# A fused FFT, expert and channel-mix kernel: expert rows and channel-mix output transposed by VectorE

### What does this kernel compute?

```python
# x: (4, 3072, 256) float32
X = np.fft.fft(np.fft.fft(x, axis=1), axis=2).real          # 12288 tokens of 256
# mixture of experts: E=8, F=1024, one expert per token
logits = normalized(X) @ normalized(emb).T / tau
e, gate = argmax(logits), softmax(logits)[e]
y[mask] = gate * (np.maximum(X[mask] @ w1[e], 0) @ w2[e])
# channel mix, prev = y shifted by one token within its sequence
xk = mu_k * y + (1 - mu_k) * prev
xr = mu_r * y + (1 - mu_r) * prev
k = np.maximum(xk @ w_k, 0)                                 # 256 -> 1024
out = sigmoid(xr @ w_r) * ((k * k) @ w_v)                   # 1024 -> 256
```

### What does the change do?

In the expert stage the rows are loaded in four stripes of 64 features, so that VectorE's 32x32 block transpose turns them into feature by token. A `rows_t` on VectorE at the head of its step replaces TensorE's `rows_in`. Gate and row number no longer come with the rows: `load_meta` loads them by themselves, one buffer for each of the first 18 blocks and two shared ones after that; there it waits until the scatter that read the buffer is done. The row number is stored as an integer. Rows of block i+2 are issued ahead of the weights of block i+2. In the channel mix receptance and value are computed feature by token, with the weights stationary and 512 tokens moving; VectorE multiplies each half in PSUM with the sigmoid and transposes it into the output tile, which is stored in four stripes. The output features of `w_v` and `w_r`, and the input features of `w1`, are reordered to suit, on the host.

```diff
@@ -247,7 +247,8 @@
         ht = part("ht", [2, FC, BT], F32R)
         assert at[0] <= xg_at
         at[0] = xg_at
-        xg = [part(f"xg{n}", [HB, ROW]) for n in range(2)]
+        xg = [part(f"xg{n}", [BT // Q, DC, Q]) for n in range(2)]
+        xgf = part("xgf", [DC, BT])
         xgt = part("xgt", [2, DC, BT], F32R)
         assert at[0] <= yo_at
         yo = [part(f"yo{n}", [HB, D]) for n in range(2)]
...
@@ -268,8 +269,9 @@
         relu = [part(f"relu{n}", [TC]) for n in range(2)]
         k2f = [part(f"k2f{n}", [TC]) for n in range(2)]
         k_split = part("k_split", [2, FC, TC], F32R)
-        sig = part("sig", [J, D])
-        yc = [part(f"yc{n}", [J, D]) for n in range(2)]
+        sig = part("sig", [DC, TC])
+        yt = part("yt", [DC, TC])
+        yc = [part(f"yc{n}", [TC // Q, DC, Q]) for n in range(2)]
         assert at[0] <= cw_at
 
         def split_views(a):
...
@@ -326,11 +328,15 @@
         w_high = sem("w_high")
         w_low = sem("w_low")
         w_in = [sem(f"w_in{n}") for n in range(2)]
-        m_meta = sem("m_meta")
         s_pad = sem("s_pad")
         s_half = sem("s_half")
         gathered = [sem(f"gathered{n}") for n in range(2)]
-        m_xtr = sem("m_xtr")
+        m_xf = sem("m_xf")
+        meta_in = [sem(f"meta_in{n}") for n in range(2)]
+
+        def meta_of(i, s):
+
+            return meta[i] if isinstance(i, int) and i < LEAD else meta[LEAD + (s - LEAD) % 2]
         m_xt = sem("m_xt")
         m_up = sem("m_up")
         m_xh = sem("m_xh")
...
@@ -354,12 +360,13 @@
         c_r = sem("c_r")
         c_v = sem("c_v")
         c_sig = sem("c_sig")
+        c_yt = sem("c_yt")
         c_y = sem("c_y")
         c_out = [sem(f"c_out{n}") for n in range(2)]
 
         block = ctx.enter_context(nc.Block())
 
-        TILE_IN = 16 * (2 * P // Q)
+        TILE_IN, TILE_OUT = 16 * (2 * P // Q), 16 * (P // Q)
 
         def wait(eng, s, n):
...
@@ -421,8 +428,18 @@
             def load_rows(i, s):
 
                 r = sp.value_load(row_of[0:1, bass.ds(i, 1)], min_val=0, max_val=E * CAPR)
-                sp.dma_start(xg[s].rearrange("p j c -> p (j c)"),
-                             rows[bass.ds(r, BT), :].rearrange("(p j) c -> p (j c)", j=HB)).then_inc(gathered[s], 16)
+                for a in range(P // Q):
+                    sp.dma_start(xg[s][a * Q:(a + 1) * Q].rearrange("i t c f -> i t (c f)"),
+                                 rows[bass.ds(r, BT), a * DC * Q:(a + 1) * DC * Q].rearrange("(t i) f -> i t f", i=Q)
+                                 ).then_inc(gathered[s], 16)
+
+            def load_meta(i, s):
+
+                r = sp.value_load(row_of[0:1, bass.ds(i, 1)], min_val=0, max_val=E * CAPR)
+                if i >= LEAD + 2:
+                    sp.wait_ge(scattered[s], i // 2 * (16 * HB))
+                sp.dma_start(meta_of(i, s)[:], rows[bass.ds(r, BT), D:ROW].rearrange("(j p) c -> p j c", j=HB)
+                             ).then_inc(meta_in[s], 16)
 
             sp.dma_start(f1[:], tab["c_f1"]).then_inc(s_f1, 16)
             x0 = x[0].rearrange("(p g) d -> p g d", g=G)
...
@@ -468,6 +485,7 @@
                 sp.wait_ge(rows_out[b], 16 * N2)
             load_rows(0, 0)
             load_rows(1, 1)
+            load_meta(0, 0)
             load_w(1, 1)
 
             def load_tails():
...
@@ -480,10 +498,13 @@
 
             def m_step(i, s):
                 if i + 2 < NB:
+                    sp.wait_ge(m_xf, i + 1)
+                    load_rows(i + 2, s)
+                if i + 1 < NB:
+                    load_meta(i + 1, 1 - s)
+                if i + 2 < NB:
                     sp.wait_ge(w_low, (i + 1) * WP)
                     load_w(i + 2, s)
-                    sp.wait_ge(m_meta, i + 1)
-                    load_rows(i + 2, s)
 
             for i in range(NB):
                 if i == C_SPLIT_AT[0] - 3:
...
@@ -534,7 +556,7 @@
             for t in range(NT - 2, NT):
                 step(t, t % 2)
             for n in range(2):
-                sp.wait_ge(c_out[n], 16 * NT // 2)
+                sp.wait_ge(c_out[n], TILE_OUT * NT // 2)
 
 
         @block.tensor
...
@@ -583,14 +605,6 @@
                 for n, (i, k) in enumerate(((0, 0), (0, 1), (1, 0))):
                     ins = mm(o, a(i), b_(k), start=first_ and n == 0, stop=last_ and n == 2)
                 return ins
-
-            def rows_in(i, s):
-                pe.wait_ge(gathered[s], 16 * (i // 2 + 1))
-                wait(pe, m_xt, i)
-                for c in range(DC):
-                    for j in range(HB):
-                        last = tp(ps[:, 6, c * BT + j * P:c * BT + (j + 1) * P], xg[s][:, j, c * P:(c + 1) * P], ident[:])
-                last.then_inc(m_xtr, 1)
 
             pe.wait_ge(s_zero, 1)
             for n in range(WARM):
...
@@ -663,8 +677,6 @@
                         feature_dft(st)
                     if 0 <= st - 1 < NK:
                         sequence_dft(st - 1)
-                    if b == B - 1 and st == NK - 1:
-                        rows_in(0, 0)
 
 
             for n in range(2):
...
@@ -700,8 +712,6 @@
 
             def m_step(i, s):
                 up(i, s)
-                if not isinstance(i, int) or i + 1 < NB:
-                    rows_in(i + 1, 1 - s)
                 if isinstance(i, int) and i == 1:
                     rank_a(B - 1)
                 if isinstance(i, int) and i == 2:
...
@@ -725,20 +735,19 @@
                     last.then_inc(c_k, 1)
                 pe.wait_ge(c_xs, t * 2 + 2)
                 wait(pe, c_sig, t)
-                for j in range(J):
-                    for c in range(DC):
-                        last = mm3(ps[:, 4 + j // 2, (j % 2) * D:(j % 2 + 1) * D],
-                                   lambda i: x_split[:, i, 1, c, j * P:(j + 1) * P],
-                                   lambda k: wr[k][:, c, :], c == 0, c == DC - 1)
+                for c in range(DC):
+                    for kc in range(DC):
+                        last = mm3(ps[:, 4 + c, :], lambda i: wr[i][:, kc, c * P:(c + 1) * P],
+                                   lambda k: x_split[:, k, 1, kc, :], kc == 0, kc == DC - 1)
                 last.then_inc(c_r, 1)
-                pe.wait_ge(c_kl, (t + 1) * FC)
-                wait(pe, c_y, t)
-                for j in range(J):
+                for c in range(DC):
+                    wait(pe, c_yt, t * DC + (c + 1 - DC))
                     for f in range(FC):
-                        last = mm3(ps[:, 6 + j // 2, (j % 2) * D:(j % 2 + 1) * D],
-                                   lambda i: k_split[:, i, f, j * P:(j + 1) * P],
-                                   lambda k: wv[k][:, f, :], f == 0, f == FC - 1)
-                last.then_inc(c_v, 1)
+                        if c == 0:
+                            pe.wait_ge(c_kl, t * FC + (f + 1))
+                        last = mm3(ps[:, 6 + c, :], lambda i: wv[i][:, f, c * P:(c + 1) * P],
+                                   lambda k: k_split[:, k, f, :], f == 0, f == FC - 1)
+                    last.then_inc(c_v, 1)
 
             for t in range(2):
                 c_step(t, t)
...
@@ -787,8 +796,8 @@
                 copy(tot.rearrange("p h c -> p (h c)"), ps[0:TH * E, 7, 0:2 * P]).then_inc(d_totc, 1)
 
             def rows_a(i):
-                act.wait_ge(m_xtr, i + 1)
-                copy(xgt[:, 0, :, :].rearrange("p c t -> p (c t)"), ps[:, 6, :]).then_inc(m_xh, 1)
+                act.wait_ge(m_xf, i + 1)
+                copy(xgt[:, 0, :, :], xgf[:]).then_inc(m_xh, 1)
 
             def squares(b, k2):
...
@@ -844,10 +853,10 @@
             def result(i, s, j):
                 act.wait_ge(m_down, i * HB + (j + 1))
                 if j == 0:
-                    act.wait_ge(m_meta, i + 1)
+                    act.wait_ge(meta_in[s], 16 * (i // 2 + 1))
                     wait(act, scattered[s], i // 2 * (16 * HB))
                 ins = nc.scalar.activation(yo[s][:, j, :], ps[:, 4 + j, 0:D], ACT.Copy,
-                                           scale=gates[s][:, j:j + 1])
+                                           scale=meta_of(i, s)[:, j, 0:1])
                 ins.then_inc(m_y, 1)
 
             def m_step(i, s):
...
@@ -900,7 +909,7 @@
 
             def high_k(t, f):
                 if f == 0:
-                    wait(act, c_v, t)
+                    wait(act, c_v, t * DC)
                 act.wait_ge(c_k2, t * FC + (f + 1))
                 copy(k_split[:, 0, f, :], k2f[f % 2][:]).then_inc(c_kh, 1)
...
@@ -915,9 +924,8 @@
                 if not isinstance(t, int) or t + 1 < NT:
                     tile_a(t + 1, 1 - s)
                 act.wait_ge(c_r, t + 1)
-                wait(act, c_y, t)
-                nc.scalar.activation(sig.rearrange("p (n j) d -> p n (j d)", n=2), ps[:, 4:6, :],
-                                     ACT.Sigmoid).then_inc(c_sig, 1)
+                wait(act, c_yt, t * DC)
+                nc.scalar.activation(sig, ps[:, 4:6, :], ACT.Sigmoid).then_inc(c_sig, 1)
 
```

(57 more changed lines are left out.)

### Where does the old version spend its time?

The page is one execution under the profiler, slowest core; times in us unless marked ns, Lnnn a source line. Parts: engine busy times, 40 slices in busy tenths (PEclk is TensorE's granted clock), DMA queues, the critical chain, the costliest instruction groups (busy, mean ns, idle before and its releaser), DMA issues.

```text
span 1504.0 us, 29588 instructions
## 1 busy us (share of the span) xinstructions
PE 1455.9 (97%) x10708; PEld 1384.2 (92%) x10708; DVE 1021.3 (68%) x1789; ACT 872.2 (58%) x1683; POOL 251.0 (17%) x225
## 2 busy tenths in 40 slices
PE   8998989999999999999999969999999999999998
PEld 7887889999999999999999959998989898999998
DVE  5767775766666666666666666767676777767674
ACT  2565474665765666665666555656565655656563
POOL 2153436552421111111111100000000000000000
PEclk9999999999999999999999989999999999999999
DMA  9323366879665666555666222111121212121200
GB/s 247 93 87 106 108 218 223 271 269 347 221 215 209 221 229 227 211 209 214 221 230 228 81 42 55 31 41 43 28 56 28 56 28 56 28 56 28 55 15 29
DMA packets 103764, 201.48 MB, mean 134 GB/s; under 512 B 65734, under 2 KB 79925, under 8 KB 95096
## 3 DMA queue, kind: packets, MB, share of 16 engines
q1 hardware_dynamic: 93816, 175.43, 36.2%
q0 software_dynamic: 9888, 25.28, 4.5%
HBM read 160.44 MB, written 42.06 MB: 135 GB/s over the span
## 4 chain that ended last, share of the span: by engine, by line
PE 75%; DVE 16%; issue 3%; ACT 3%; DMA 1%; SPq 1%; DVEq 0%; POOL 0%; POOLq 0%; ACTq 0%
PE ps L584 64%; DVE k_split L1221 8%; DVE k2f L1228 6%; PE ps L619 3%; PE ps L657 3%; PE ps L592 2%; PE ps L644 1%; PE ps L645 1%; ACT k_split L905 1%; ACT relu L911 1%; DMA we_raw<-w_e 1%; DVE zv L1109 1%; DVE zu L1109 1%; SPq L496 0%; DVE we L1090 0%
## 5 line engine op out<-in xcount | busy, mean ns | idle before, releaser
L584 PE MATMUL ps<-we,ht 128*128 128x256 f32 x2640 | 332.6, 285 | 1.7 <-DVE ht L1162 1.5
L584 PE MATMUL ps<-xgt,we 128*128 128x256 f32 x2640 | 323.3, 282 | 4.0 <-DVE we L1090 4.0
L584 PEld LDWEIGHTS ps<-we,ht 128*128 128x128 f32 x2640 | 321.9, 190 | 2.8 <-DVE ht L1162 2.3
L584 PEld LDWEIGHTS ps<-xgt,we 128*128 128x128 f32 x2640 | 317.7, 189 | 4.6 <-issue 4.6
L584 PE MATMUL ps<-w_split,k_split 128*128 128x256 f32 x2304 | 282.5, 284 | 3.7 <-DVE k_split L1221 3.5
L584 PEld LDWEIGHTS ps<-w_split,k_split 128*128 128x128 f32 x2304 | 277.5, 192 | 8.5 <-DVE k_split L1221 8.5
L1162 DVE SCALAR_TENSOR_TENSOR ht<-ps,ht 128x512 fp32r<-128x512 f32 x220 | 146.5, 686 | 201.0 <-ACT ht L841 193.2
L584 PE MATMUL ps<-x_split,w_split 128*128 128x512 f32 x1152 | 267.1, 391 | 12.8 <-DVE x_split L1215 12.8
L1090 DVE TENSOR_TENSOR we<-we_raw,we 128x1024 fp32r<-128x1024 f32 x220 | 263.8, 1221 | 18.4 <-ACT we L783 18.1
L584 PEld LDWEIGHTS ps<-x_split,w_split 128*128 128x128 f32 x1152 | 215.8, 189 | 57.0 <-issue 13.0
L783 ACT CAST we<-we_raw 128x1024 fp32r<-128x1024 f32 x220 | 225.9, 1055 | 4.4 <-DMA we_raw<-w_e 4.4
(11 more groups left out here) (134 smaller groups left out, 1235.9 us busy)
## 6 DMA issues: line engine op xcount, KB each, us to landing
we_raw<-w_e SPq DMA_DIRECT2D x55, 2048.0 KB
xg<-rows SPq DMA_DIRECT2D x55, 258.0 KB
xm<-moe SPq DMA_DIRECT2D x96, 128.0 KB, 2.9
out<-yc SPq DMA_DIRECT2D x24, 512.0 KB, 3.2
xin<-x SPq DMA_DIRECT2D x15, 768.0 KB, 7.7
rows<-tailc SPq DMA_DIRECT2D x9, 258.0 KB
moe<-yo,ids POOLq DMA_INDIRECT x110
rows<-xr,pos POOLq DMA_INDIRECT x96
```

Source lines behind the costliest of these rows:

```text
L584: ins = mm(o, a(i), b_(k), start=first_ and n == 0, stop=last_ and n == 2)
```

### How long did it take before?

| | before |
|---|---|
| median of 3 runs | 1507.6 us |
| profiled execution, its own time | 1506.25 us |
| profiled execution, span | 1504.0 us |
| TensorE matmul busy | 1455.9 us (97%) |
| VectorE busy | 1021.3 us (68%) |
| ScalarE busy | 872.2 us (58%) |
| GpSimd busy | 251.0 us (17%) |
| granted TensorE clock, mean | 0.986 |
| DMA | 103764 packets, 201.48 MB |
| chain that ended last | TensorE 75%, VectorE 16% |

### What did the forecast say?

TensorE, running back to back, was taken as the bound in both stages: 1507.6 - 19 (expert transposes) - 47 (channel tiles) + 2 (last store) = 1443 us, 8 in 10 within 1430 to 1463 us.

### What happened to the run time?

Change in run time: -2.7%.

The change makes the kernel faster: 1465.1 us median (1463.44 to 1468.36, 4 runs) against 1507.84 us beside it, a ratio of 0.973 (95% interval 0.9715 to 0.9746), 42.7 us less. A second series of the same kernel, measured later, gave 0.9724 (0.9707 to 0.9741). The forecast was 1443 us with a range of 1430 to 1463: right in direction, too low by 22 us.

A forecast was written before the change was run, and what follows sets the result against it.

The forecast's parts named there:

- The channel tile: Channel stage: a tile falls from 25.0 to 23.0 us with 108 matmuls of 512 columns, 47 us over 24 tiles.
- the remainder of the subtraction: Channel tile: 25.0 - 11.60 (value) - 3.19 (receptance) leaves 10.2 us for 48 key matmuls, 213 ns each.
- A matmul of 512 columns: Channel stage: 213 ns against 121 ns for 256 columns, 12% less per column.
- VectorE was said to keep up: Channel stage: VectorE gains about 1.5 us of work per tile, half during the value projection, and keeps up, though barely.
- The last store: End of the channel stage: the last tile's store in 256-byte pieces adds some 2 us.
- Removing the transposes: Expert stage: TensorE's four transposes, a slot of 0.36 us in each of 54 steps, go away, 19 us.
- The way to the other side: Expert steps from 19 on: weights queue behind a waiting load; last 36 steps lose 3 us each, about 1550 us; slower 0.06.

### Why was the prediction partly wrong?

The change was forecast at 1443 us, 65 us off; it took 1465.1 us, 42.7 us off. **The main cause of the measured gain is TensorE's shorter instruction stream: with the channel-mix half alone the kernel took 1478.9 us beside 1507.2 us, 28 us off, and with the expert half alone 1494.9 us, 12 us off.** The mechanism was right in both stages. The size of one term was wrong, and the losses at crowded DMA queues were left out. In the two traces the terms are 29.3 us for the channel tiles and 22.4 us for the expert steps, less 8.4 us lost in the expert stage and 1.8 us at the end: 41.5 us, and the spans differ by 1504.0 - 1462.6 = 41.4 us.

1. *The channel tile was said to fall from 25.0 to 23.0 us, 2.0 us less in each of 24 tiles, 47 us.* This is the step that failed. A tile took 25.70 us and takes 24.48 us, 1.22 us less, 29 us in all, so this term alone was 18 us too large; the forecast missed by 22. The 25.0 us came from dividing a window of 300 us by the 12 tiles' worth of squarings in it. The squarings stand together in the first half of a tile, so the window caught 12 groups of them though it holds only 300 / 25.70 = 11.7 tiles. The error of 0.7 us then fell whole on the key matmuls, the remainder of the subtraction: they seemed to take 10.2 us, 213 ns each, when they took 10.9 us and 227 ns. That false price was then given to all 108 matmuls of the new tile. Two starts of the same group in neighbouring tiles of the timeline would have shown the 25.70.

2. *A matmul of 512 columns was said to be 12% cheaper per column than one of 256.* It is 6% cheaper: 226.7 ns against 2 x 120.8 ns. With receptance and value cut back to 256 columns, weights still stationary and output still transposed by VectorE, the kernel took 21 us more than the change, and 96 value matmuls took 11.52 us where 48 of 512 columns take 10.88 us. That kernel's tile took 25.31 us. So of the 1.22 us a tile, 0.83 are the fixed time of 60 matmuls fewer, some 14 ns each, and the other 0.39 are mostly short waits around receptance that went away; the orientation by itself gave no more than the 0.08 us by which the 96 value matmuls came out shorter. The Trainium skill, in "TensorE: Matmul & The Clock Gate", section "Back-to-back issue gap", gives a single isolated matmul N / 2.4 + 2.5 ns on a warm array, which would be 216 ns and 109 ns, and a stream of weight loads and matmuls about 131 ns at 512 columns. The traces agree with neither: 227 and 121 ns for these fp32r matmuls in a stream, each with a new weight tile.

3. *VectorE was said to keep up with two more transposes and two products per tile.* It does. Two transposes of 0.71 us and two products of 0.69 us run in place of one product of 1.23 us; the first pair falls into the value matmuls, and the tile has no wait of TensorE in it.

4. *The last store was said to cost some 2 us more.* From the end of TensorE's last matmul to the end of the span it took 4.6 us before and takes 6.4 us after, 1.8 us more.

5. *Removing the transposes was said to give 0.36 us in each of 54 expert steps, 19 us.* It gives 0.415 us, from 11.87 to 11.45 us, 22 us. With four transposes of an unused tile put back on TensorE the step was 11.88 us again and the kernel 19 us slower by the ratios. But 8 of the 22 us were lost again, which the forecast had nowhere in its sum: 3.6 us in steps 0 to 2 and 4.3 us in steps 12 and 13.

6. *The way to the other side was weights that land late.* It was named for all steps from 19 on, at 3 us each. There it doesn't occur: weights issued at 801.60 us are cast at 810.30 us with no wait. It does occur, once, in step 13, where 2.25 MB of channel-mix weights, and shortly before them 2 MB of tail rows, share the queues with the expert weights. The timelines of the changed kernel there, with SyncE's issues, ScalarE and TensorE:

```profile
348.42 0.35 SPq L426 DMA_DIRECT2D we_raw<-w_e  x1
...
351.54 5.24 SPq L517 DMA_DIRECT2D w_raw<-w_r  x1
...
362.58 0.36 SPq L426 DMA_DIRECT2D we_raw<-w_e  x1
```

```profile
373.63 1.04 ACT L792 CAST we<-we_raw 128x1024 fp32r<-128x1024 f32 x1 [5.03 <-DMA we_raw<-w_e]
```

```profile
376.59 7.89 PE L606 MATMUL ps<-we,ht 128*128 128x256 f32 x42 [3.62 <-DVE ht L1170]
```

The weights of block 14 took 11 us from issue to cast, where 8.7 to 8.9 us are usual. They were also issued late: 362.58 - 348.42 = 14.16 us after those of block 13, not 11.45, since SyncE stood 5.24 us at the issue of the last channel-mix matrix. Of the 4.9 us by which they were late, 2.7 came from the late issue and 2.2 from the slower transfer. ScalarE stood 5.03 us before them, and the hidden operations behind its cast kept TensorE idle for 3.62 us. The 42 matmuls that follow take 7.89 us, 188 ns each, because the granted clock from 376 to 380 us is 0.50, which is 1.2 GHz; it fell during that pause. The step took 17.93 us where 11.45 is normal. With the channel-mix weights loaded one matrix a step behind the expert loads, step 13 took 11.39 us, but the kernel, at 1465.0 us, was not faster beyond the intervals.

7. *Why the queues filled up.* A block's rows now come in 1024 pieces of 256 bytes by four transfers. With the rows in 256 pieces of 1 KB by one transfer (then in another order, so that the output is not the reference's), the kernel was 8.7 us faster than the change by the ratios, step 13 fell to 13.17 us, and the DMA share of the steady stretch from 385 to 850 us went from 0.68 to 0.60. How much of the time was the pieces and how much SyncE's three issues fewer a block, no run shows. The Trainium skill, in "DMA: Bandwidth & Descriptors", section "Specifications", wants at least 512 bytes a transfer for line rate. The traces agree: in the steady stretch the engines are busy 0.68 of the time to move 217 GB/s, where they moved 216 GB/s at a share of 0.60 before, and from 340 to 385 us they are full and move 301 GB/s, where they moved 313 GB/s at a share of 0.84 before.

What stays open is the start. In step 1 TensorE pauses for nothing that the profile shows, starting a few matmuls every 0.7 or 1.4 us, and ScalarE stands still for 7 to 10 us in the same stretch: steps 1 and 2 together took 32.5 us in one profile of the changed kernel and 32.9 us in another, and 31.0 us in the kernel before, which has such pauses too. With GpSimd's scatters of steps 0 to 2 cut to none, one and three, steps 1 and 2 took 24.9 us. So that series of scatters takes part in it. Whether the pause is a late refill of instructions is not shown: in the changed kernel, where the pause ends at 240.3 us, the 16 KB packets of an instruction queue stand at 226.5 and 248.5 us, and only an 8 KB packet of another instruction queue stands near its end, at 238.5 us. With the rows in pieces of 1 KB a 16 KB packet does stand there (245.5 us, the last pause ending at 244.8). And no run delayed or sped up a refill by itself. The Trainium skill, in "Runtime: NRT & Kernel Launch", section "Instruction fetch mechanics", says that an engine's instructions are refilled in blocks of 16 KiB over a DMA queue of its own. The size agrees for one of the two instruction queues of the page of the profile (30 packets, 0.49 MB), not for the other (32 packets, 0.26 MB).

### What carries over to other kernels?

Where TensorE is the bound, merge matmuls to 512 columns, and count what it gives by the fixed part: 13 to 15 ns for each matmul saved, 6% here. Short waits that go with it come on top, and are read from the gaps between the rows. Take the period of a loop from two starts of the same group in neighbouring rounds, never from a count in a window, and never price a group by what is left over after subtracting others. When an operation moves off TensorE by way of a finer load, look for the stretches where the DMA engines are already nearly full (0.84 busy here from 340 to 385 us), since here the finer load cost no time where they were 0.60 busy, and did there. Thinning GpSimd's scatters in the first three steps, with the one-off loads spread as well, gave back more than was lost (ratio 0.9667 to the kernel before, against 0.973 for the change as made); spreading the loads alone gave nothing sure (0.9705).

### What did the runs show of the hardware?

- fp32r matmuls with a new 128x128 weight tile each start 120 to 121 ns apart at 256 columns, whichever operand is stationary, and 226.7 ns at 512; in the expert stage 96 of 256 columns take 11.45 us, 119 ns each.
- Four fp32 transposes of 128x128 cost TensorE a slot of 0.36 us, and 0.42 us a step in all. VectorE takes 0.70 us to transpose the same 128x512 elements in 32x32 blocks.
- In one pause of 3.6 us in a dense stretch TensorE's granted clock fell to 1.2 GHz, which cost about 2.8 us more (42 matmuls at 188 ns, not 120 ns). After a pause of 2.40 us and, six matmuls later, one of 0.76 us it fell as well (36 matmuls in 5.93 us, in the kernel with thinned scatters and spread weights); in the kernel before it stayed at 2.4 GHz after pauses of 0.76 us between full stretches.
- Moving a load did not remove the lost time while the queues were full: with the weights of block 1 moved ahead of its rows and the channel-mix weights spread, steps 1 and 13 took 11.4 and 11.5 us, but steps 2 and 12 took 21.1 and 18.2 us, and the kernel was no faster (0.9742 against 0.9724 beside it).
